# Added blocks of the half experts written back to PSUM: two of three kinds move out of the SBUF work buffer

### Which function is being tuned?

```python
x = attention(q, k, v)                      # 1536 x 512
for e in range(8):                          # first layer, P from a gate
    h = np.maximum(x @ w1[e], 0.0)          # 1536x512 @ 512x1024
    out += P[:, e:e + 1] * (h @ w2[e])      # 1536x1024 @ 1024x512
x = out
for e in range(4):                          # second layer, p from domain_probs
    h = np.maximum(x @ w1[e], 0.0)
    out += p[:, e:e + 1] * (h @ w2[e])
```

### What does the change do?

c11 and c21 are no longer rows 3 and 5 of the SBUF buffer `work`, shared by both groups, but the PSUM banks whose product they are added to: c11 is chain_b[g], c21 is chain_c[g]. VectorE's addition writes the bank that it reads, and relu (ScalarE) and the rest (VectorE) read it there. c22 stays in SBUF, because P4 is still to be accumulated on the plain product in chain_c. A bank is now free for its next product only when the rest has been taken, so the waits of TensorE go from `added` to `hh_done`; and one wait that protected the shared c21 buffer is gone.

```diff
--- before.py
+++ after.py
@@ -1208,7 +1208,8 @@
                    x_ps[:, :, :].rearrange("p a b -> p (a b)")[:, 0:SIDE]]
         y_banks = [y_ps[0][:, :], y_ps[1][:, :], h_ps[1][:, :], x_ps[:, :, :].rearrange("p a b -> p (a b)"),
                    y_ps[0][:, :], y_ps[1][:, :]]
-        s1, u2_first, u4, c11, c22, c21 = (work[:, i, :] for i in range(6))
+        s1, u2_first, u4, c22 = (work[:, i, :] for i in (0, 1, 2, 4))
+        c11, c21 = chain_b, chain_c
         u2 = [u2_first, u2_second[:, :]]
         raw_w1 = stage[:, 0:2, :].rearrange("p a (b g j f) -> p (a b) g j f", b=2, g=2, j=2)
         raw_w1_flat = stage[:, 0:2, :].rearrange("p a (b c) -> p (a b) c", b=2)
@@ -1427,7 +1428,7 @@
         def side_p2(pe, ph, q, g, begins):
 
             operand_ready(pe, ph, q, P2, g, begins)
-            at_least(pe, added, 6 * (q - 1) + (1 if g == 0 else 3))
+            at_least(pe, hh_done, 8 * (q - 1) + (1 if g == 0 else 4))
             if g == 1 and isinstance(q, int) and q == 0:
 
                 pe.wait_ge(gate_dve, GATE_STEPS)
@@ -1442,7 +1443,7 @@
         def side_p7(pe, ph, q, g, begins):
 
             operand_ready(pe, ph, q, P7, g, begins)
-            at_least(pe, added, 6 * (q - 1) + (5 if g == 0 else 6))
+            at_least(pe, hh_done, 8 * (q - 1) + (6 if g == 0 else 8))
             if g == 1:
 
                 at_least(pe, yy_done, SUPER_TILES * (q - 1) + 4)
@@ -1476,7 +1477,7 @@
                 elif n == 2:
                     pe.wait_ge(hh_done, 8 * q + 7)
                 elif n == 3:
-                    pe.wait_ge(added, 6 * q + 6)
+                    pe.wait_ge(hh_done, 8 * q + 8)
                 else:
                     pe.wait_ge(yy_done, SUPER_TILES * q + n - 3)
             for f in (2 * part, 2 * part + 1):
@@ -1528,7 +1529,7 @@
             turn = 8 * (ph - 1) + 4 * side + k
             if k < 2:
 
-                pe.wait_ge(added, 6 * q + (1 if k == 0 else 3))
+                pe.wait_ge(hh_done, 8 * q + (1 if k == 0 else 4))
             else:
                 pe.wait_ge(x2_done, turn - 1)
             for n in range(SIDE_TILES):
@@ -1585,7 +1586,7 @@
                 else:
                     act.wait_ge(yy_mm, SUPER_TILES * q)
             act.wait_ge(added, 6 * q + (1 if g == 0 else 3))
-            act.activation(quarter(hh_hi, g, 0, 0), c11, ACT.Relu).then_inc(hh_hi_done, 1)
+            act.activation(quarter(hh_hi, g, 0, 0), c11[g], ACT.Relu).then_inc(hh_hi_done, 1)
 
         def relu_c22(act, q, g):
             act.wait_ge(added, 6 * q + (2 if g == 0 else 4))
@@ -1593,7 +1594,7 @@
 
         def relu_c21(act, q, g):
             act.wait_ge(added, 6 * q + (5 if g == 0 else 6))
-            act.activation(quarter(hh_hi, g, 0, 1), c21, ACT.Relu).then_inc(hh_hi_done, 1)
+            act.activation(quarter(hh_hi, g, 0, 1), c21[g], ACT.Relu).then_inc(hh_hi_done, 1)
 
         def relu_c12(act, q, g):
             act.wait_ge(d_mm, 2 * q + g + 1)
@@ -1645,7 +1646,7 @@
 
                 dve.wait_ge(sums_done, X_SUMS * ph + sum_order(ph).index(X_S1) + 1)
             dve.wait_ge(kept_done, 6 * q + 3 * g + 1)
-            dve.tensor_tensor(c11, chain_b[g], s1, ALU.add).then_inc(added, 1)
+            dve.tensor_tensor(c11[g], chain_b[g], s1, ALU.add).then_inc(added, 1)
 
         def add_c22(dve, q, g):
             dve.wait_ge(c_mm, 4 * q + g + 1)
@@ -1655,10 +1656,7 @@
         def add_c21(dve, q, g):
             dve.wait_ge(c_mm, 4 * q + g + 3)
             dve.wait_ge(kept_done, 6 * q + 3 * g + 2)
-            if g == 1:
-
-                dve.wait_ge(hh_done, 8 * q + 6)
-            dve.tensor_tensor(c21, chain_c[g], u2[g], ALU.add).then_inc(added, 1)
+            dve.tensor_tensor(c21[g], chain_c[g], u2[g], ALU.add).then_inc(added, 1)
 
         def rest_of_quarter(dve, q, number, g, f, side, source):
 
@@ -1692,26 +1690,26 @@
                 q = 2 * p + hf
                 more, new = not is_last_half(q), begins and hf == 0
                 add_c11(dve, ph, q, 0, new)
-                rest_of_quarter(dve, q, 1, 0, 0, 0, c11)
+                rest_of_quarter(dve, q, 1, 0, 0, 0, c11[0])
                 add_c22(dve, q, 0)
                 rest_of_quarter(dve, q, 2, 0, 1, 1, c22)
                 rest_of_quarter(dve, q, 3, 0, 1, 0, chain_a[0])
                 add_c11(dve, ph, q, 1, new)
-                rest_of_quarter(dve, q, 4, 1, 0, 0, c11)
+                rest_of_quarter(dve, q, 4, 1, 0, 0, c11[1])
                 if more:
                     difference(dve, q + 1, 0)
                     difference(dve, q + 1, 1)
                 add_c22(dve, q, 1)
                 add_c21(dve, q, 0)
                 rest_of_quarter(dve, q, 5, 1, 1, 1, c22)
-                rest_of_quarter(dve, q, 6, 0, 0, 1, c21)
+                rest_of_quarter(dve, q, 6, 0, 0, 1, c21[0])
                 rest_of_quarter(dve, q, 7, 1, 1, 0, chain_a[1])
                 if more:
                     difference(dve, q + 1, 2)
                     difference(dve, q + 1, 3)
                 add_c21(dve, q, 1)
                 add_output(dve, ph, p, hf, 0, begins)
-                rest_of_quarter(dve, q, 8, 1, 0, 1, c21)
+                rest_of_quarter(dve, q, 8, 1, 0, 1, c21[1])
                 turns, ahead = begins and ph in (1, 2), ends and ph + 1 < len(PHASES)
                 if ahead and hf == 0 and ph + 1 >= 2:
 
```

### What did one profiled run look like?

The page is one execution under the profiler, slowest core; times in us unless marked ns, Lnnn a source line. Parts: engine busy times, 40 slices in busy tenths (PEclk is TensorE's granted clock), DMA queues, the critical chain, the costliest instruction groups (busy, mean ns, idle before and its releaser), DMA issues.

```text
span 1635.1 us, 24950 instructions
## 1 busy us (share of the span) xinstructions
PE 1613.8 (99%) x8423; PEld 1434.3 (88%) x8423; DVE 1059.8 (65%) x1717; ACT 675.5 (41%) x1371; POOL 707.4 (43%) x475
## 2 busy tenths in 40 slices
PE   6999999999999999999999999999999999999999
PEld 4887778998898899899899899889889988989988
DVE  7777577566566566876656656678655668565663
ACT  4655423344344344344334334434434434433432
POOL 3334204345345444543544534545444454453451
PEclk8999999999999999999999999999999999999999
DMA  5443301221221211212122122122121213212211
GB/s 164 148 120 120 110 1 53 78 78 51 77 76 52 77 65 64 78 52 78 52 77 77 51 77 77 51 77 77 53 70 60 77 52 110 84 52 78 77 52 39
DMA packets 70927, 121.13 MB, mean 74 GB/s; under 512 B 5824, under 2 KB 18112, under 8 KB 70848
## 3 DMA queue, kind: packets, MB, share of 16 engines
q1 hardware_dynamic: 69760, 118.02, 21.8%
q10 hardware_dynamic: 1088, 2.10, 0.4%
HBM read 116.96 MB, written 3.15 MB: 73 GB/s over the span
## 4 chain that ended last, share of the span: by engine, by line
PE 92%; DVE 6%; issue 1%; ACT 0%; DMA 0%; SPq 0%; DVEq 0%; ACTq 0%
PE h_ps L903 11%; PE h_ps L905 11%; PE h_ps L904 11%; PE y_ps L904 10%; PE y_ps L905 10%; PE y_ps L903 10%; PE x_ps L905 4%; PE x_ps L903 4%; PE x_ps L904 4%; PE pt_ps L905 2%; PE pt_ps L904 2%; PE s_ps L905 2%; PE pt_ps L903 2%; PE s_ps L903 2%; PE s_ps L904 2%; PE x_ps L639 1%
## 5 line engine op out<-in xcount | busy, mean ns | idle before, releaser
L1313 POOL TENSOR_TENSOR w_lo<-stage,w_hi 128x1024 fp32r<-128x1024 f32 x88 | 223.5, 2564 | 386.2 <-ACT w_hi L1308 386.2
L1294 POOL TENSOR_TENSOR w_ops<-stage,w_ops 128x512 fp32r<-128x512 f32 x176 | 231.6, 1327 | 339.2 <-ACT w_ops L1289 339.2
L1666 DVE SCALAR_TENSOR_TENSOR hh_lo<-work,hh_hi 128x384 fp32r<-128x384 f32 x264 | 266.5, 1014 | 95.3 <-ACT hh_hi L1588 54.7
L905 PE MATMUL y_ps<-w_hi,hh_lo 128*128 128x512 f32 x704 | 274.9, 390 | 0.0
L904 PE MATMUL y_ps<-w_lo,hh_hi 128*128 128x512 f32 x704 | 274.7, 390 | 0.0
L903 PE MATMUL y_ps<-w_hi,hh_hi 128*128 128x512 f32 x704 | 274.6, 390 | 0.0
L1560 ACT ACTIVATE work<-h_ps 128x384 f32<-128x384 f32 x88 | 43.3, 492 | 460.0 <-PE h_ps L905 460.0
L903 PE MATMUL h_ps<-x_sums,w_ops 128*128 128x384 f32 x528 | 176.9, 335 | 1.2 <-ACT work L1566 1.2
L905 PE MATMUL h_ps<-x_sums,w_ops 128*128 128x384 f32 x528 | 176.7, 335 | 0.0
L904 PE MATMUL h_ps<-x_sums,w_ops 128*128 128x384 f32 x528 | 176.6, 334 | 0.0
L905 PEld LDWEIGHTS y_ps<-w_hi,hh_lo 128*128 128x128 f32 x704 | 132.1, 188 | 27.7
(11 more groups left out here) (222 smaller groups left out, 3619.5 us busy)
## 6 DMA issues: line engine op xcount, KB each, us to landing
stage<-moe_w SPq DMA_DIRECT2D x88, 1024.0 KB, 5.0
v_sb<-v_windows SPq DMA_DIRECT2D x24, 256.0 KB, 3.3
k_raw<-k_twice SPq DMA_DIRECT2D x24, 256.0 KB, 2.9
k_sb<-k_windows SPq DMA_DIRECT2D x12, 256.0 KB, 2.8
q_raw<-q_twice SPq DMA_DIRECT2D x24, 128.0 KB, 3.2
result<-acc SPq DMA_DIRECT2D x12, 256.0 KB, 2.0
stage<-moe_w SPq DMA_DIRECT2D x4, 512.0 KB, 5.4
stage<-moe_w ACTq DMA_DIRECT2D x4, 512.0 KB, 4.2
```

Of the source, the lines that this page charges most:

```text
L905: return pe.matmul(dst, w_lo, m_hi, start=False, stop=last, skip_group_check=adds_on)
L1294: pool.tensor_tensor(w1_op(i, 1), RAW_OPS[i], w1_op(i, 0).bitcast(F32), ALU.subtract).then_inc(ops_done, 1)
L1313: pool.tensor_tensor(lo, raw, hi.bitcast(F32), ALU.subtract).then_inc(w2_done, 1)
L1666: dve.scalar_tensor_tensor(quarter(hh_lo, g, f, side), source, 0.0, quarter(hh_hi, g, f, side).bitcast(F32), ALU.max, ALU.subtract).then_i ...
```

### What were the times without the change?

| | us |
|---|---|
| time, median of 3 runs | 1638.03 (1637.99 to 1638.8) |
| the profiled execution's own time | 1636.95 |
| its span | 1635.1 |
| TensorE (PE) busy | 1613.8 (99%) |
| VectorE (DVE) busy | 1059.8 (65%) |
| GpSimd (POOL) busy | 707.4 (43%) |
| ScalarE (ACT) busy | 675.5 (41%) |

### What was predicted before the run?

The prediction took TensorE to bound the half experts, so of 89 us saved on VectorE and ScalarE only 1.2 us of waits could count. The sum of 0 to -1 us gave 1637.6 us, range 1636.2 to 1638.9.

### Did it help?

The kernel needs nearly the same time, 0.12% less.

| | before | after |
|---|---|---|
| time, median of 20 runs, us | 1637.41 (1636.45 to 1638.8) | 1635.78 (1632.84 to 1637.19) |
| ratio, 95% interval | | 0.9988 (0.9983 to 0.9994) |
| the profiled execution: time / span, us | 1636.95 / 1635.1 | 1634.62 / 1632.7 |
| busy us: PE / DVE / ACT / POOL | 1613.8 / 1059.8 / 675.5 / 707.4 | 1615.1 / 952.8 / 671.3 / 682.3 |

The kernel is 1.6 us (0.12%) faster, a small gain that stands clear of zero. VectorE lost 107 us of work, GpSimd 25 us.

What follows compares the result with a forecast made beforehand.

Steps and rivals of the forecast that it cites:

- Nothing holds up TensorE, its list of waits has 1.2 us.: Half experts: TensorE is the bound, matmuls evenly 0.23 us apart; only 1.2 us in three waits involves other engines.
- None of the 89 us saved on VectorE and ScalarE lies on the path, only the 1.2 us can be touched: 0 to -1 us.: Savings of 81 us on VectorE's rests and 8 us on ScalarE's relus miss the path setting the end: 0 to -1 us.
- 176 rests save 0.46 us each, 81 us.: VectorE: two of three rests now read PSUM, taking 552 ns instead of a mean of 1014 ns, 81 us saved.
- The moved waits are harmless, the slack at output product n = 3 is 1.46 us.: TensorE's output product n = 3 now needs the last rest, which ended 1.46 us before it began and will be shorter.
- The rival: Longer PSUM additions or rests start n = 3 0.1 us late in 44 halves: 4.4 us, 1642.4 us; slower over 0.2%: 0.05.
- The number.: Whole kernel: 1637.6 us, no measurable change, range 1636.2 to 1638.9; chance of staying within 0.2% 0.90.

### Why was the prediction wrong?

In each of the 44 half experts TensorE computes seven block products, P1 to P7, for each of two groups of features. P5 can start only when ScalarE has copied the PSUM bank chain_a into the SBUF buffer u2, and in ScalarE's order this copy stood behind the relu of c11, which in turn waits for VectorE's addition that makes c11. A phase is one layer and one half of the tokens; at the three turns to the next phase VectorE has sums of the new tokens to make as well. The other halves are called loop halves here.

**Main cause.** The kernel became 1.6 us faster (1637.41 to 1635.78 us, ratio 0.9988, interval 0.9983 to 0.9994) because TensorE waited less for one thing, that copy. With the copy put ahead of the relu and nothing else changed, the kernel before took 1634.54 us, ratio 0.9983 (0.9974 to 0.9992), and lost all of this wait; with the same swap the change added nothing more (1634.48 us, and the stretch of the half experts equal to 0.01 us).

**"Nothing holds up TensorE, its list of waits has 1.2 us."** This is the step that failed. The 1.2 us were three waits of 0.4 us at the turns, but each cost 0.65 us, since the matmul after the wait also started late against its neighbour (0.25 instead of 0.17 us): 2.0 us in three. Besides, 0.02 to 0.04 us were lost at P5 in 23 of 37 loop halves, 0.7 us together, and the list of waits has no entry for that. The prediction rested on the timeline of one half, whose matmuls looked evenly spaced at a resolution of 0.01 us; a loss of 0.03 us in a half of 31 us can't be seen so, but it is plain when the lengths of all halves are laid side by side.

**"None of the 89 us saved on VectorE and ScalarE lies on the path, only the 1.2 us can be touched: 0 to -1 us."** That the gain would come from this wait was right. That none of the saved work lay on the path was not, and the size was too small: on the profiled executions the half experts gained 2.0 us, 1.3 us at the three turns (0.65 to 0.22 us lost at each) and 0.7 us in the loops. Small parts of the saved work stood right ahead of the copy. The relu of c11 fell from 526 to 492 ns while the addition grew by 16, so the copy ended about 0.02 us earlier in group 0. In group 1, where 14 of the 23 losses were, VectorE's addition came 0.14 us earlier in a half that was looked at, because the rest ahead of it was shorter, and the copy ended 0.10 us earlier. With c11 alone in PSUM all losses of the loops were gone and 0.73 us with them; how much of that is the relu and how much VectorE was not separated. At the turns the shorter rest of c21 counted: with c21 alone in PSUM each of the three turns gave back 0.4 us, of 1.28 us in all.

**"176 rests save 0.46 us each, 81 us."** VectorE's rests are its instructions that make the low parts hh_lo from an added block and hh_hi. The moved ones took 555 ns on the average (548 to 558 by bank), as forecast, but they saved 107 us and not 81, because the 1014 ns was not their mean. It is the mean of all 264 rests that read SBUF, and a mixture: the median was 560 ns and the longest 2093. Of the eight rests of a half only three were long, the first (2.02 us on the average), the second (0.88) and the last (1.52). The first and the last were moved, with two others that took 0.56 us anyway; the second, of c22, stayed in SBUF and still fell to 0.59, 13 us in all. Against these 120 us stand somewhat longer additions and sums, and neighbouring instructions overlap, so VectorE's busy time fell by 107 us in all. The first rest took 1.99 us in a loop half before, starting while GpSimd was in its two 2.5 us subtractions, and 0.56 us after at the same place. The Trainium skill, page "SBUF — State Buffer", section "Who interferes with whom", says that a VectorE instruction with two SBUF inputs contends with a GpSimd instruction that reads SBUF, and one with at most one SBUF input, outside the two-port modes, doesn't; the traces agree (1.99 against 0.56 us).

**Where VectorE's saving went at a turn.** In the half ahead of the second phase, the last rest fell from 1.67 to 0.55 us and the next subtraction of an x sum from 1.55 to 0.95, together 1.7 us. Of this, 0.2 us went in VectorE's wait for the next output product. VectorE then came sooner to a sum of tokens (an x sum) that it had done in 0.95 us before, met GpSimd's last subtraction and took 2.04 us for it. The kernel after (start us, us, engine, line):

```profile
688.01 1.27 DVE L1399 TENSOR_TENSOR x_sums<-last_sum,x_sums 128x768 fp32r<-128x768 f32 x1
689.20 2.04 DVE L1366 TENSOR_TENSOR work<-work,x_lo 128x768 f32<-128x768 f32 x1
```

```profile
686.46 2.00 POOL L1295 TENSOR_TENSOR w_ops<-stage,w_ops 128x512 fp32r<-128x512 f32 x1
688.43 2.00 POOL L1295 TENSOR_TENSOR w_ops<-diff_last,w_ops 128x512 fp32r<-128x512 f32 x1
```

and the kernel before at the same two steps:

```profile
690.17 1.27 DVE L1398 TENSOR_TENSOR x_sums<-last_sum,x_sums 128x768 fp32r<-128x768 f32 x1
691.36 0.95 DVE L1365 TENSOR_TENSOR work<-work,x_lo 128x768 f32<-128x768 f32 x1
```

```profile
688.62 2.01 POOL L1294 TENSOR_TENSOR w_ops<-diff_last,w_ops 128x512 fp32r<-128x512 f32 x1
```

Before, GpSimd had ended at 690.63 when the sum began at 691.36. So 1.1 us was given back there, and of the 1.7 us only 0.4 us reached the addition that stands ahead of P5's copy.

**"The moved waits are harmless, the slack at output product n = 3 is 1.46 us."** A PSUM bank is now free for its next product only after the last read of it by VectorE, and the bank of the output product n = 3 was the tightest. Right: the slack grew to 2.58 us, and no wait of TensorE at an output product appeared. The rival, additions or rests so much longer on PSUM that n = 3 starts late (1642.4 us), did not come: the additions of c11 grew by 16 ns.

**The number.** 1637.6 us was a forecast of 0.4 us less than the 1638.03 us given for the kernel before. The change of 0.12% lies within the 0.2% forecast, but it is clear of zero, and the range of 1636.2 to 1638.9 was drawn around a gain of at most 1 us and missed the 1635.78 by 0.4 us. Part of that is the starting point: 1638.03 was the median of 3 runs, and that of 20 is 1637.41. From 1638.03 the measured gain of 1.6 us would have ended at 1636.4, inside the range. The forecast gain of 0.4 us was too small all the same.

### What carries over to other kernels?

When an engine is busy 99% of the time, measure its repeating unit of work in every repetition and compare the lengths: small late releases show as 0.03 us here and there and in no list of waits. On the engine that feeds it, put what the bottleneck waits for ahead of what it doesn't; here swapping two instructions of ScalarE gave 2.8 us, more than taking 107 us of work from VectorE (in the matmul starts, 3.1 against 2.0 us). And look at the spread of a group before using its mean: 1014 ns was 0.56 us alone and up to 2.1 us in collision.

### What did the runs show of the hardware beyond this?

- A release can be late for TensorE without an idle gap: when the copy ended 0.18 to 0.23 us before P5's first matmul, several of the matmuls that followed started 0.18 instead of 0.17 us apart, 0.02 to 0.04 us in sum; from 0.24 us on nothing was lost. Between them there is no sharp edge: with c21 alone in PSUM some halves lost nothing at 0.20 us and some lost at 0.227. What in TensorE stretches the starts was not tried.
- ScalarE's relu was 34 ns shorter with its source in PSUM (526 to 492 ns). The Trainium skill, page "Perfetto Trace Analysis", section "Optimizing Scalar/DVE Operations", gives ScalarE about 93 ns of access overhead on SBUF and 51 on PSUM, a difference of 42 ns, and says that profiled lengths hold about twice that. The trace agrees in direction, and its 34 ns lie near the single difference and not near twice that.
- The same section of the Trainium skill's page "Perfetto Trace Analysis" gives VectorE about 60 ns on SBUF and 125 on PSUM. The rests here don't show such a difference: 558 ns with one source in PSUM, 560 ns as the median with both in SBUF.
